# Routing of a capacity-limited mixture of experts: five limits in front and two inside the expert stage, one later list, one-hot tables built six columns at a time

### Which function is being tuned?

```python
# attn: X = real(fft over features of fft over sequence), x is 4 x 2496 x 256, result as 9984 x 256
def _moe_ref(x, w_gate, w1, w2):                 # E = 8 experts, F = 1024
    cap = N // E                                 # 1248 tokens for each expert
    logits = x @ w_gate
    flat = logits.flatten()
    order = np.argsort(-flat)                    # all token-expert pairs, best first
    for idx in order:
        tok, e = (int(idx) // E, int(idx) % E)
        if assigned[tok] >= 0 or counts[e] >= cap:
            continue
        assigned[tok] = e
        counts[e] += 1
    for e in range(E):
        mask = assigned == e
        h = np.maximum(x[mask] @ w1[e], 0.0)
        out[mask] = h @ w2[e]
    return out

def _moe2_ref(x, w_gate, w_output_gate, w1, w2): # no capacity
    e_idx = np.argmax(x @ w_gate, axis=1)
    gate_w = softmax(x @ w_gate)[np.arange(N), e_idx]
    eom = 1.0 / (1.0 + np.exp(-(x @ w_output_gate)))
    for e in range(E):
        mask = e_idx == e
        ye = np.maximum(x[mask] @ w1[e], 0.0) @ w2[e]
        out[mask] = gate_w[mask, None] * eom[mask, e, None] * ye
    return out

out = _moe2_ref(_moe_ref(attn_out, ...), ...)
```

### What does the change do?

Limits 0 to 4 are found in front, 5 and 6 in stage 1; the eighth expert takes what is left, as before. The first list serves five experts, and one later list, begun at tile 28, serves the other three. In stage 1 a limit's round takes one group of tiles instead of two tiles: the compare is issued at the group's first tile, the count stands behind a hidden chunk of the next group (the second one, or the fourth at the group where a limit closes), the mark behind the fifth, the move in the next group's first tile. The fifth limit has no gate matmuls beside it, as the four before it do them all. The one-hot tables are written for six columns in three VectorE instructions (equal for the tile, equal for the lane, times the column number) instead of two for each column, and scaled in one ScalarE instruction instead of six; the ring holds 3 batches of 6 columns instead of 4 of 4. The first name and compare of a hidden limit stand around the first tiles' transposes, and the computation of token numbers behind the first group's hidden activations.

```diff
-HOTS = 4
-RING = 4
-SERIAL = 4
-LISTS = ((0, 4), (4, 6), (6, 8))
-BATCHES = -(-(N // P) // HOTS)
-LIMIT_AT = {0: 4, 10: 5, 30: 6}
-FINAL_AT = 40
-LIST_AT = {20: 1, 42: 2}
-PIECE = 2 * HOTS
-PIECES_OF_LIST = -(-(N // P) // PIECE)
+HOTS = 6
+RING = 3
+SERIAL = 5
+LISTS = ((0, SERIAL), (SERIAL, E))
+BATCHES = N // P // HOTS
+assert BATCHES * HOTS == N // P
+COMPARE_AT = {-1: (5, 0), 0: (5, 1), 1: (5, 2), 2: (5, 3), 3: (6, 0), 4: (6, 1), 5: (6, 2), 6: (6, 3)}
+CLOSE_AT = {3: 5, 7: 6}
+FINAL_AT = 7
+COUNT_BEHIND = {-1: 3, 3: 3, 7: 3}
+MARK_BEHIND = 4
...
+STEP = [e * TPE + k for e in range(E) for k in FIRSTS]
+PLACES_AT = STEP[FINAL_AT + 1]
+BATCHES_AT = dict(zip(range(PLACES_AT + 3, PLACES_AT + 12), (1, 2, 2, 1, 2, 2, 1, 1, 1)))
+BATCHES_AT = {n: range(sum(w for m, w in BATCHES_AT.items() if m < n), sum(w for m, w in BATCHES_AT.items() if m <= n))
+              for n in BATCHES_AT}
...
+def group_of(n):
+
+    e, k = divmod(n, TPE)
+    gi = max(i for i in range(NG) if FIRSTS[i] <= k)
+    return e * NG + gi, k - FIRSTS[gi]
...
+                    if 2 * ph < E:
+                        for f in range(FCH // ROUNDS):
+                            gate_part(ph * 2 * FCH + r * (FCH // ROUNDS) + f)
                 new_count(ph, ind8)
-                for f in range(FCH):
-                    gate_part(ph * 2 * FCH + FCH + f)
...
+            def scatter(to, batch, b, ring, hot, q, first, last):
+
+                pe.wait_ge(s_lanes if ring == RING else s_slow_lanes, batch + 1)
+                for i in range(HOTS):
+                    u = batch % ring * HOTS + i
+                    mm = pe.matmul(to, hot_r[:, u, :], hot[:, u, :, 0:q], start=(first and i == 0),
+                                   stop=(last and i == HOTS - 1))
+                mm.then_inc(s_hot_used if ring == RING else s_slow_used, 1)
+
+            for b in range(BATCHES):
+                q = list_width(0)
...
+            def route_list(n):
+
+                if n - 1 in BATCHES_AT:
+                    now = BATCHES_AT[n - 1]
+                    route_read(s_added, now[-1] + 1)
+                    for b in now:
+                        scatter(list_at(), BATCHES + b, b, RING, hot_q, list_width(1), b == now[0], b == now[-1])
 
             def route_move(n):
 
-                ph, part = limit_at(n)
-                if part in MOVE_STEPS:
-                    r = MOVE_STEPS.index(part)
+                G, j = group_of(n)
+                if j == 0 and G - 1 in COMPARE_AT:
+                    ph, r = COMPARE_AT[G - 1]
                     route_read(s_moved, (ph - SERIAL) * ROUNDS + r + 1)
                     move(ph, r)
-
-            def route_count(n):
-
-                ph, part = limit_at(n)
-                if part in COUNT_STEPS:
-                    r = COUNT_STEPS.index(part)
+                if n == PLACES_AT + 1:
+                    route_read(s_prefixed, 1)
+                    prefix(bank[7][:, 160:160 + E], 2, s_pre)
+
+            def route_new(n):
+
+                G, j = group_of(n)
+                if j == 1 and G in CLOSE_AT:
+                    route_read(s_closed, CLOSE_AT[G] - SERIAL + 1)
+                    new_count(CLOSE_AT[G], ind8)
+
+            def route_count(G, f):
+
+                if f != COUNT_BEHIND.get(G, 1):
+                    return
+                if G in COMPARE_AT:
+                    ph, r = COMPARE_AT[G]
                     route_read(s_pass, ph * ROUNDS + r + 1)
                     above_count(ph, r)
-                if part == MOVE_STEPS[-1]:
-                    route_read(s_closed, ph - SERIAL + 1)
-                    new_count(ph, ind8)
-                if n == FINAL_AT:
-                    route_read(s_closed, E - 1 - SERIAL + 1)
+                if G == FINAL_AT:
+                    route_read(s_closed, E - SERIAL)
                     new_count(E - 1, hot8)
...
                        if not final:
                             for f in range(FCH):
                                 hidden(*nxt, f)
+                                if fast:
+                                    route_count(e * NG + gi, f)
...
             for f in range(FCH):
                 hidden(0, 0, 0, f)
+                route_count(-1, f)
...
+            def lanes(batch, ring, hot, q):
+
+                act.wait_ge(s_hot if ring == RING else s_slow_hot, batch + 1)
+                u = batch % ring * HOTS
+                v = hot[:, u:u + HOTS, 1, 0:q]
+                act.activation(v, v, ACT.Copy, scale=cc("lane")).then_inc(s_lanes if ring == RING else s_slow_lanes, 1)
+
+            for b in range(BATCHES):
+                lanes(b, RING, hot_q, list_width(0))
...
-            def one_hots(g, j, q):
-
-                batch = g * BATCHES + j // HOTS
-                if j % HOTS == 0 and batch >= RING:
-                    dve.wait_ge(s_hot_used, batch - RING + 1)
-                u = batch % RING * HOTS + j % HOTS
-                dve.tensor_scalar(hot_r[:, u, :], iota_b[:], pos_lo[:, j:j + 1], None, ALU.is_equal)
-                ins = dve.tensor_scalar(hot_q[:, u, 0, 0:q], iota_b[:, 0:q], pos_hi[:, j:j + 1], float(j + 1),
-                                        ALU.is_equal, ALU.mult)
-                if j % HOTS == HOTS - 1 or j == NT1 - 1:
-                    ins.then_inc(s_hot, 1)
+            def one_hots(link, batch, b, ring, hot, q):
+
+                if batch >= ring:
+                    dve.wait_ge(s_hot_used if ring == RING else s_slow_used, batch - ring + 1)
+                u = slice(batch % ring * HOTS, batch % ring * HOTS + HOTS)
+                c = slice(b * HOTS, b * HOTS + HOTS)
+
+                def column(t, w):
+                    return t[:, :, None].to_broadcast([P, HOTS, w])
+
+                def lane(w):
+                    return iota_b[:, None, 0:w].to_broadcast([P, HOTS, w])
+
+                dve.tensor_tensor(hot[:, u, 1, 0:q], lane(q), column(pos_hi[:, c], q), ALU.is_equal)
+                link(dve.tensor_tensor(hot_r[:, u, :], lane(P), column(pos_lo[:, c], P), ALU.is_equal))
+                dve.tensor_tensor(hot[:, u, 0, 0:q], hot[:, u, 1, 0:q], column(cc("iota")[:, c.start + 1:c.stop + 1], q),
+                                  ALU.mult).then_inc(s_hot if ring == RING else s_slow_hot, 1)
...
-            for j in range(NT1):
-                one_hots(0, j, T1 // 2)
+            q = list_width(0)
+            for b in range(BATCHES):
+                one_hots(link, b, b, RING, hot_q, q)
             shut(link, open_log)
             dve.wait_ge(s_hot_used, BATCHES)
-            rows(link, bank[2][:, 0:T1].rearrange("p (o q) -> p o q", o=2), *LISTS[0])
+            rows(link, bank[2][:, 0:2 * q].rearrange("p (o q) -> p o q", o=2), *LISTS[0])
             dve.sem_inc(m1.row, 1)
-            tokens(link, *LISTS[0])
 
             on_limit = Count(dve, s_limit)
 
             def routing(n):
 
                 link = on_limit.link
-                g, piece = piece_at(n)
-                if g is not None:
-                    for j in range(piece * PIECE, min((piece + 1) * PIECE, NT1)):
-                        one_hots(g, j, 2 * TPE)
-                g, piece = piece_at(n - 1)
-                if g is not None:
-                    dve.wait_ge(s_hot_used, g * BATCHES + min((piece + 1) * (PIECE // HOTS), BATCHES))
+                G, j = group_of(n)
+                q = list_width(1)
+                for b in BATCHES_AT.get(n, ()):
+                    one_hots(link, BATCHES + b, b, RING, hot_q, q)
+                if n - 1 in BATCHES_AT:
+                    now = BATCHES_AT[n - 1]
+                    dve.wait_ge(s_hot_used, BATCHES + now[-1] + 1)
                     sums = acc[:].rearrange("p (o q) -> p o q", o=2)
-                    if piece == 0:
+                    if now[0] == 0:
                         link(dve.tensor_copy(sums, list_at()))
                     else:
                         link(dve.tensor_tensor(sums, sums, list_at(), ALU.add))
-                    dve.sem_inc(s_added, 1)
-                    if piece == PIECES_OF_LIST - 1:
-                        rows(link, sums, *LISTS[g])
+                    dve.sem_inc(s_added, len(now))
+                    if now[-1] == BATCHES - 1:
+                        rows(link, sums, *LISTS[1])
                         dve.sem_inc(m1.row, 1)
-                        tokens(link, *LISTS[g])
-                if n - 1 in LIST_AT:
-                    positions(link)
-                if n in LIST_AT:
-                    g = LIST_AT[n]
-                    dve.wait_ge(s_given, LISTS[g][0] + 3 if g < len(LISTS) - 1 else E)
-                    running(link)
-                    slot_base(link, g)
-                    dve.wait_ge(s_pre, g + 1)
-                    link(dve.tensor_tensor(quota[:], quota[:], bank[7][:, 160:160 + E], ALU.add))
-                    dve.sem_inc(s_prefixed, 1)
-                ph, part = limit_at(n)
-                if part == 0:
-                    name(link, open_log)
```

(107 more changed lines are left out.)

46 lines of the change are left out of this document (9 added, 37 removed).

### Where does the old version spend its time?

How to read it: one execution, slowest core, us unless ns; L and a number is a source line. 1 busy time by engine, 2 the same in 40 slices (tenths; PEclk the granted TensorE clock), 3 DMA queues, 4 the chain that set the end, 5 groups by cost and what they waited for, 6 DMA issues and landing times.

```text
span 1480.8 us, 32252 instructions
## 1 busy us (share of the span) xinstructions
PE 1315.6 (89%) x10921; PEld 1212.1 (82%) x10922; DVE 806.1 (54%) x2405; ACT 366.2 (25%) x996; POOL 567.4 (38%) x556
## 2 busy tenths in 40 slices
PE   6999759659999887897889999499999999999996
PEld 4767759548888776787878899499999999999996
DVE  3724758867565887658775543454443333334332
ACT  1003000242222343122443332112222222222221
POOL 2800050027464635345435655151244233354411
PEclk9999655569999999899999999799999999999998
DMA  9607233101211212021212222131123222223110
GB/s 340 207 1 235 100 123 128 38 29 50 73 50 62 67 54 68 15 73 50 66 56 67 73 79 82 38 100 43 36 71 98 77 71 71 72 69 97 43 46 22
DMA packets 70738, 116.32 MB, mean 79 GB/s; under 512 B 7784, under 2 KB 50545, under 8 KB 70640
## 3 DMA queue, kind: packets, MB, share of 16 engines
q1 hardware_dynamic: 46864, 72.40, 14.5%
q0 software_dynamic: 11808, 31.03, 6.3%
q10 hardware_dynamic: 11968, 11.63, 2.8%
HBM read 81.87 MB, written 34.45 MB: 79 GB/s over the span
## 4 chain that ended last, share of the span: by engine, by line
PE 66%; DVE 16%; issue 2%; DMA 1%; ACT 1%; POOL 1%; another core or an unknown queue 0%; POOLq 0%; SPq 0%; DVEq 0%; ACTq 0%
PE bank L1029 19%; PE bank L1031 19%; PE bank L1030 19%; PE bank L938 4%; PE bank L927 3%; DVE hot_r L1621 2%; DVE hot_q L1622 2%; DVE arena L1532 2%; DVE hT_low L1768 2%; PE bank L1165 1%; PE bank L1041 1%; ACT hT_high L1273 1%; DMA arena<-in_w2a_t 1%; POOL weights_low L666 1%; DVE place_f L1817 1%
## 5 line engine op out<-in xcount | busy, mean ns | idle before, releaser
L1029 PE MATMUL bank<-weights_high,hT_high 128*128 (+1 forms) x1328 | 397.3, 299 | 3.1 <-DVE hT_low L2075 2.6
L1031 PE MATMUL bank<-weights_high,hT_low 128*128 (+1 forms) x1328 | 385.9, 291 | 0.0
L1030 PE MATMUL bank<-weights_low,hT_high 128*128 (+1 forms) x1328 | 385.4, 290 | 0.4 <-issue 0.4
L1029 PE MATMUL bank<-xT_high,weights_high 128*128 128x256 f32 (+1 forms) x1072 | 336.8, 314 | 4.7 <-DVE hT_low L1768 2.5
L1031 PE MATMUL bank<-xT_high,weights_low 128*128 128x256 f32 (+1 forms) x1072 | 332.9, 310 | 0.0
L1030 PE MATMUL bank<-xT_low,weights_high 128*128 128x256 f32 (+1 forms) x1072 | 332.2, 310 | 0.0
L1029 PEld LDWEIGHTS bank<-weights_high,hT_high 128*128 128x128 f32 x1328 | 257.8, 194 | 3.7 <-issue 3.4
L1031 PEld LDWEIGHTS bank<-weights_high,hT_low 128*128 128x128 f32 x1328 | 258.2, 194 | 0.3 <-issue 0.3
L1030 PEld LDWEIGHTS bank<-weights_low,hT_high 128*128 128x128 f32 x1328 | 257.6, 194 | 0.4 <-issue 0.4
L1029 PEld LDWEIGHTS bank<-xT_high,weights_high 128*128 128x128 f32 x1072 | 205.3, 191 | 20.3 <-DVE hT_low L1768 6.9
L1031 PEld LDWEIGHTS bank<-xT_high,weights_low 128*128 128x128 f32 x1072 | 204.0, 190 | 11.6
(11 more groups left out here) (249 smaller groups left out, 1602.5 us busy)
## 6 DMA issues: line engine op xcount, KB each, us to landing
arena<-middle ACTq DMA_DIRECT2D x44, 258.0 KB
spectrum<-arena SPq DMA_DIRECT2D x39, 256.0 KB, 2.2
arena<-in_w2a_t SPq DMA_DIRECT2D x8, 1024.0 KB, 5.7
raw<-in_w1a SPq DMA_DIRECT2D x8, 1024.0 KB
raw<-in_w2a SPq DMA_DIRECT2D x8, 1024.0 KB
raw<-in_w1b SPq DMA_DIRECT2D x8, 1024.0 KB
raw<-in_w2b SPq DMA_DIRECT2D x8, 1024.0 KB
arena<-in_x SPq DMA_DIRECT2D x4, 768.0 KB, 4.6
```

Of the source, the lines that this page charges most:

```text
L1029: pe.matmul(out_, a[0], b[0], start=start, stop=False)
L1030: pe.matmul(out_, a[0], b[1], start=False, stop=False)
L1031: return pe.matmul(out_, a[1], b[0], start=False, stop=stop)
```

### How long did it take before?

| | |
|---|---|
| time, median of 3 | 1475.03 us (1474.89 to 1475.84) |
| profiled execution | 1482.61 us, span 1480.8 us |
| TensorE matmul busy | 1315.6 us (89%) |
| VectorE busy | 806.1 us (54%) |
| ScalarE busy | 366.2 us (25%) |
| GpSimd busy | 567.4 us (38%) |

### Did it help?

Faster: a run takes 2.8% less time than it did.

The changed kernel takes 1433.95 us (1432.55 to 1436.71), the kernel before 1474.96 us (1474.63 to 1475.84) beside it: a ratio of 0.9723, 95% interval 0.9707 to 0.974, 41 us less. The profiled executions differ by a little more, with spans of 1480.8 and 1435.0 us, 45.8 us apart.

What follows compares the result with a forecast made beforehand. Bound by a VectorE-TensorE chain in front of the expert stage, and by TensorE from that stage on. Terms: 21 - 13.5 - 38 = -30.5 us, giving 1444 us, range 1430 to 1459.

Steps and rivals of the forecast that it cites:

- a longer front: In front of the expert stage: a fifth limit adds 25.7 us, less 2 and 3 us saved; about 21 us more.
- less matmul work: TensorE in the expert stage: four of 12 counting rounds go, 9.0 us, and one of two lists, 4.5 us; 13.5 us less.
- less idle time of TensorE: Expert stage, in front of counts and list matmuls: three quarters of 50.5 us idle time go, 38 us.
- six columns in three instructions cost VectorE a third of before: VectorE's one-hot tables in the expert stage: named as one reason for 38 us less TensorE idle time.
- The wait of 2.6 us behind the gate matmuls: In front: the prefix sum no longer waits behind 6.8 us of gate matmuls; put at 2 us less.
- 3 us off for the tables: In front: 78 columns take 24.2 us singly, 13 six-column batches of 1.6 us take 21 us; 3 us less.
- The counts behind hidden chunks: Expert stage: counts stand behind a group's hidden matmuls; named as one reason for 38 us less TensorE idle time.
- The rival in the prediction: Expert stage: compares delay hidden activations, idle time moves, only 13.5 us return against 21; 1483 us; slower had chance 0.08.

### Why was the prediction right, and where its terms were off?

The forecast was a gain of 30.5 us, from three terms, all on the path that sets the end: a longer front, less matmul work in the expert stage, and less idle time of TensorE in it, as VectorE would be late less often. Measured were 41 us in the medians and 45.8 us between the two profiled executions, inside the range given (1430 to 1459 us), and for the main reason given. The three terms came to 27.2 us in the profiles; a fourth, TensorE's lower clock behind its waits, had no place in the sum and brought some 18 us more. That the time still lies inside owes something to a range of 29 us.

**The main cause.** In the kernel before, TensorE idled 68.9 us in the expert stage. Most of it was VectorE being late: with the one-hot tables of two lists (26.5 us of idle time in front of the lists' matmuls) and with the counting rounds and sums of new tokens that it couldn't reach in time (24.0 us). Either of two parts of the change removes about half of these 50.5 us by itself, with the lower clock behind them. With the tables written six columns at once (and a list in 7 tiles instead of 10), the kernel took 1442.85 us instead of 1476.24, and these waits were 27.6 us. With the fifth limit in front and one later list, but tables column by column, it took 1447.82 instead of 1475.75, and they were 25.5 us; of this gain of 28 us the fifth limit alone lost 9.9, and going from two later lists to one on top of it gave 37.8. The changed kernel, which has both, took 1433.95, so the two gains of 33 and 28 us overlap by about 20 us. With the six-column tables undone the changed kernel took 14.1 us more, where they had been worth 33.4 us in the kernel before: half of what they speed up in the stage is gone with the second list. One wait is neither part's: the last limit's sum of new tokens waited 6.5 us with either alone, and 0.0 us with the rounds placed by groups of tiles, with the tables in either form.

**Why the tables were so slow there.** The prediction said that six columns in three instructions cost VectorE a third of before. They don't. Alone in front they cost nearly the same: 22.8 us for 78 columns beside 23.5. In the expert stage of the changed kernel, its one list took 27.8 us of VectorE six columns at once and, with only that undone, 45.2 us column by column, so 60% and not a third. There GpSimd splits weights beside it, and VectorE's short instructions stretch to the length of GpSimd's. In the kernel before, the eight columns from 574.1 us on took 8.0 us, 1 us a column (VectorE's timeline, then GpSimd's: start us, us):

```profile
574.11 1.14 DVE L1621 TENSOR_SCALAR hot_r<-iota_b,pos_lo 128x128 bf16<-128x128 bf16 x1
...
575.86 1.30 DVE L1622 TENSOR_SCALAR hot_q<-iota_b,pos_hi 128x20 bf16<-128x20 bf16 x1
577.07 0.24 DVE L1621 TENSOR_SCALAR hot_r<-iota_b,pos_lo 128x128 bf16<-128x128 bf16 x1
...
580.95 1.26 DVE L1622 TENSOR_SCALAR hot_q<-iota_b,pos_hi 128x20 bf16<-128x20 bf16 x1
```

```profile
575.84 1.29 POOL L666 TENSOR_TENSOR weights_low<-raw,weights_high 128x512 fp32r<-128x512 f32 x1
...
580.92 1.26 POOL L666 TENSOR_TENSOR weights_low<-raw,weights_high 128x512 fp32r<-128x512 f32 x1
```

The instructions of 1.26 to 1.30 us lie on GpSimd's tensor operations of 1.26 to 1.29 us; between them an instruction of the same kind takes 0.24 us. TensorE then waited 4.81 us, as VectorE took over the list's sum so far only behind these tables:

```profile
582.42 0.27 PE L998 MATMUL bank<-hot_q,hot_r 128*128 128x40 bf16 x4 [4.81 <-DVEq L1704]
```

The six-column form has 3 instructions where the column form has 12, and it stretches too, but less: its 128x768 instruction took a mean of 1141 ns in the expert stage beside 950 ns in front. The Trainium skill, GPSIMD Engine Reference, section Key points, says that GpSimd shares its SBUF interfaces with VectorE, with contention where VectorE's instruction has two SBUF inputs or is in a two-port mode. The token numbers below agree: one of their instructions with two SBUF inputs took 1.31 us beside GpSimd and 0.21 us in front. The stretched table instructions of 1.26 to 1.30 us have one such input, and no row here shows their mode. That the column form pays more because more of its instructions meet one of GpSimd's is read from these rows; no run took GpSimd's splits away. ScalarE's scaling changed with the form as well (17.8 to 5.8 us for that list), and its share in the 14.1 us wasn't measured apart.

**The front.** Forecast were 21 us more, measured 22.7 (first transpose at 336.0 instead of 313.3 us). The fifth limit cost 25.5 us even without its gate matmuls: its later counting rounds stand 4.65 us apart, as do those of the limit before it with gate matmuls between them. The wait of 2.6 us behind the gate matmuls went, as said. The forecast took 3 us off for the tables, 24.2 us of columns against 21. Both were off: the columns had taken 23.5 us, and the six-column form took 22.8, so 0.7 us went. Six columns took 1.76 us, not the 1.6 us from the rate of the compare, as each of the two 300-element instructions took 0.47 us.

**The matmul work.** Forecast 13.5 us less; measured counts 26.9 to 16.9 us and list matmuls 8.9 to 4.1 us, 14.8 us less. But moved alone the fifth limit loses: with only it in front the kernel took 1485.61 us, 9.9 us more than before. It pays together with what it allows: the first list then serves five experts and one later list the other three, and with that added the kernel took 1447.82 us.

**The idle time.** Three quarters of 50.5 us were to go, 38 us; in front of counts and list matmuls 41.2 us went. In the whole stage it was only 35.1 us, as the change made a wait of its own. The token numbers, small instructions put behind the first group's hidden activations, meet GpSimd's splits there, and the transposes behind them wait 7.6 us. The changed kernel's VectorE, and TensorE waiting for it:

```profile
358.75 0.18 DVE L1635 TENSOR_SCALAR tok_m<-row_f 128x50 f32<-128x50 f32 x1
...
367.15 1.31 DVE L1650 TENSOR_TENSOR tok_h<-tok_h,tok_m 128x50 f32<-128x50 f32 x1
368.50 0.21 DVE L1651 TENSOR_TENSOR tok<-tok,tok_h 128x50 f32<-128x50 f32 x1
368.74 0.42 DVE L1756 TENSOR_TENSOR xT_low<-bank,xT_high 128x256 fp32r<-128x256 f32 x1
```

```profile
369.31 0.66 PE L1043 MATMUL bank<-cst,arena 128*128 128x128 f32 x2 [5.06 <-DVE xT_low L1756]
```

They take 10.0 us there. In front, where VectorE waits for the first gathers anyway, they take 3.5 us and delay nothing; put back there, the kernel took 1428.50 us, 5.5 us less. The counts behind hidden chunks, which the prediction named as one reason, wait for nothing (0.0 us). With six of the eight rounds between result tiles the kernel took 4.6 us more, and 8.4 of the 9.0 us that counts then waited stood in front of one round, whose compare came behind these same token numbers.

**The missing term.** TensorE's busy time in the expert stage fell by 34.6 us, 19.8 us more than the work taken out. The same 640 matmuls went from a mean of 313 to 303 ns, and others of equal number and shape fell too (299 to 292 and 298 to 290 ns), because TensorE ran less at its lower clock level. In the kernel before, the wait for the last limit's sum of new tokens (TensorE's timeline), and the stretches around it (us; then busy time of PE, PEld, DVE, ACT, POOL; granted clock, DMA share, GB/s):

```profile
680.08 0.68 PE L950 MATMUL bank<-arena,ones_b 128*128 128x48 bf16 x13 [6.54 <-DVE arena L1744]
```

```profile
680.00:682.00 2.00, 1.92 (x20) 1.95 (x21) 0.52 (x2) 0.37 (x1) 0.00 (x0) 0.50 0.04 8
682.00:684.00 2.00, 2.00 (x11) 2.00 (x10) 1.93 (x6) 0.00 (x0) 1.90 (x2) 0.50 0.09 20
684.00:686.00 2.00, 2.00 (x14) 2.00 (x14) 0.22 (x1) 0.00 (x0) 1.92 (x2) 0.73 0.11 45
686.00:688.00 2.00, 2.00 (x19) 2.00 (x18) 1.17 (x2) 0.66 (x2) 1.91 (x3) 1.00 0.00 0
```

TensorE was idle for 6.54 us, the granted clock fell to 0.5 (1.2 GHz) and came back some 5 us after the work did. So a wait of this size costs again what runs slowly behind it. The wait of 4.81 us for the list, shown above, did the same: at a granted clock of 0.5 the result matmuls behind it took 0.43 us, and 0.29 us ahead of it:

```profile
584.19 0.43 PE L1029 MATMUL bank<-weights_high,hT_high 128*128 128x272 f32 x1
```

Over stretches of 2 us of the expert stage, TensorE's busy time times one minus the granted clock came to 26.9 us before and 8.9 us after: 18 of the 19.8 us. The Trainium skill, TensorE: Matmul & The Clock Gate, section "HAM oscillation — how this bites in real kernels", tells of a kernel whose TensorE falls back to the lower clock in the waits between its tiles and starts each next one slowly; this trace agrees, behind its waits of 6.54 and 4.81 us. Not every drop is of this kind: one at 373 us in the kernel before follows a counting round whose matmuls had gaps of under 0.5 us, and of six rounds moved between result tiles in the changed kernel the five without a long wait in front caused none. What starts those stays open.

**The sum again, from the profile:** +22.7 in front, -14.8 of work, -35.1 of idle time, -19.8 of clock and +1.2 behind the stage give -45.8 us; the clock's figure is what is left of the fall in busy time, a us or two of it small matmuls of the fifth limit beside its counts. The medians say 41: the kernel before's profiled execution was 7.6 us over its median, the changed one's 2.8 us. Which of the terms holds these 5 us isn't known.

**The rival in the prediction**, that a 3 us compare in front of the hidden activations would give the idle time back (1483 us), didn't occur: in front of its 512-column matmuls TensorE waits 0.4 us in the stage for VectorE's part of the hidden activations, where the kernel before waited 2.5 us, and 0.6 us in front of the 256-column ones.

### What carries over to other kernels?

Where a second engine prepares small tables for TensorE, time it beside GpSimd and not alone: the two forms of the tables took 22.8 and 23.5 us alone in front, and 27.8 and 45.2 us beside weight splits. Two changes that remove the same waits don't add up (33 and 28 us gave 41); try each alone before keeping both. Count the lower clock behind a wait with the wait: here about 18 us beside 35 us of idle time. And look where small work was moved to: token numbers moved behind the first group cost 5.5 us that the old place gave for nothing.

### What did the hardware show that was not expected?

VectorE instructions of 0.24 us took up to 1.3 us beside GpSimd's tensor operations, and a row of 14 small ones 10.0 us instead of 3.5 us. Five counting rounds of 78 narrow matmuls, each between result tiles, left the granted clock at full speed.
